# Two maximum tiles in each attention unit, an earlier start, and ten expert buffers

## The edit

- The maximum tiles of a pair are ordered by half of the queries. Each half has its own join, transpose, row `mrow[:, half]`, pair of transfers and semaphore; the scores wait for their half at units 0 and 6. The tiles are placed by `max_tiles(s, u)`: two to a unit from unit 3 of step s - 1 to unit 2 of step s. Pair 0 has half its tiles in step -1 and half in units 0 to 3 of step 0.
- The second half row is sent by SyncE in the next step, between the K and the Q transfers of the pair then in preparation (in steps 6 and 7, where there is none, in front of everything but the weights and v).
- The constant rows of `ops` are set by 30 memsets on GpSimd instead of 16 transfers. The q of pairs 0 and 1 and the centroids are loaded by ScalarE's queue. Pairs 0 and 1 use more PSUM banks, and `hi` is doubled.
- ScalarE copies `ou` and the prepared tiles ahead of the unit's exponentials; `evac_z` and `normalise` come two units later than before; the weight split of GpSimd moves to units 7, 8, 10 and 11. The additions of step 6's last four units move from VectorE to GpSimd.
- In the last stage a tenth buffer `wet` is filled once the logits are there; the combination transposes and `turn(1)` are spread among the expert products; the last unit waits for each of its four transfers by itself.

```diff
-    W_LO = (5, 7, 9, 10)
+    W_LO = (7, 8, 10, 11)
-    NRING = NEARLY + NCK + NWEB
+    NRING = NEARLY + NCK + NWEB + 1
+        def max_tiles(s, u):
+            if s == -1:
+                return [(0, 3 * (u - 4) + j) for j in range(3)] if 4 <= u < 8 else []
+            if s == 0 and u < 4:
+                return [(0, NHM + 3 * u + j) for j in range(3)]
+            if s == 0 and u < 6:
+                return [(1, 3 * (u - 4) + j) for j in range(3)]
+            if 0 <= s < NP - 1 and u >= OFF:
+                return [(s + 1, 2 * (u - OFF) + j) for j in range(2)]
+            if s >= 1 and u < OFF:
+                return [(s, NMAX - 2 * (OFF - u) + j) for j in range(2)]
+            return []
+        def max_row(s, u):
+            if s == -1 and u == 8:
+                return 0, 0
+            if s == 0 and u == 4:
+                return 0, 1
+            if 0 <= s < NP - 1 and u == 9:
+                return s + 1, 0
+            if s >= 1 and u == OFF:
+                return s, 1
+            return None
+        def send_m(eng, m, half):
+            eng.wait_ge(mT_taken, 2 * m + half + 1)
+            for head, row in ((0, 96), (1, 32)):
+                eng.dma_start(ops[row:row + 1, m % OPR, head, Q2, half * HALF:(half + 1) * HALF].bitcast(F32),
+                              mrow[head * TH:(head + 1) * TH, half, :].bitcast(F32)).then_inc(dist_m[m % OPR][half], 16)
...
                         for x_, t1, t2 in ((0, K1, K2), (1, Q1, Q2)):
+                            if s >= 1 and x_ == 1:
+                                send_m(sp, s, 1)
                             sp.wait_ge(hi_ready, 4 * r + 2 * x_ + 2)
...
-                    if u == 0 and head == 0:
-                        pe.wait_ge(dist_m[i % OPR], 32 * (i // OPR + 1))
+                    if kt == 0 and head == 0:
+                        pe.wait_ge(dist_m[i % OPR][h], 32 * (i // OPR + 1))
...
+                for slot in range(OPR):
...
+                        pool.memset(ops[r0:r0 + rows, slot, head, t, :].bitcast(F32), value).then_inc(filled, 1)
...
         def sync_moe(sp):
+            sp.wait_ge(lg_ready, 1)
+            load_ew(sp, NRING - 1)
             for L in range(NRING, len(EW)):
                 sp.wait_ge(ew_used, L - NRING + 1)
                 load_ew(sp, L)
...
+            def layer2(L):
...
+                if L < LAST:
+                    pe.wait_ge(ew_in[L % NRING], 64 * (L // NRING + 1))
...
+                    if L == LAST and f == 0:
+                        pe.wait_ge(last_in[j], 16)
```

More of the change, by code:

```diff
@@ L59, in clustered_attention_rational_ffn_soft_moe @@
     NMAX = 2 * T * 2
+    NHM = NMAX // 2
+    NFILL = 10
     SR = 3
@@ L97, in clustered_attention_rational_ffn_soft_moe @@
         qconst = sb("qconst", [P, 1])
-        x = sb("x", [P, KD, B * S])
+        xs = ExitStack()
+        x = sb("x", [P, KD, B * S], F32, xs)
+        xs.close()
+        hrel = sb("hrel", [P, NG, F2])
+        hT = sb("hT", [P, NG, KF2, P])
+        cT = sb("cT", [3 * SLOTS, NTILE, P], F32R)
+        beside = sb("beside", [P, KD * B * S - NG * F2 - NG * KF2 * P - NTILE * P])
         phi_sb = sb("phi_sb", [P, KD, SLOTS])
@@ L195, in rawbank, with clbank, ohbank, z_off @@
         def rawbank(r, n):
-            return sbank[n] if r == 0 and n < 3 else misc
+            return sbank[n] if r <= 1 and n < 3 else misc
+        def clbank(r, h):
+            return zbank if r == 0 and h == 1 else misc
+        def ohbank(r, h):
+            return obank if r == 0 and h == 1 else misc
+        mxrow = mbank[1][0:T, HALF:HALF + P]
+        OFF = 3
+        def max_tiles(s, u):
[20 more added lines that the diff above has]
+            return None
+        def z_off(g):
+            return 3 if T * g + T + 3 >= UN * (NP - 1) else 5
         cent_in, coef_in, cent_dup_in = sem("cent_in"), sem("coef_in"), sem("cent_dup_in")
-        kq_in = [sem(f"kq_in{i}") for i in range(2)]
+        kq_in = [[sem(f"{x_}_in{i}") for x_ in "kq"] for i in range(2)]
         v_in = [sem(f"v_in{i}") for i in range(3)]
@@ L204, in clustered_attention_rational_ffn_soft_moe @@
         dist_oh = [sem(f"dist_oh{i}") for i in range(OPR)]
-        dist_m = [sem(f"dist_m{i}") for i in range(OPR)]
-        fill_set, filled = sem("fill_set"), sem("filled")
+        dist_m = [[sem(f"dist_m{i}_{h}") for h in range(2)] for i in range(OPR)]
+        filled = sem("filled")
         ident_set, const_set, dve_const, pool_self = sem("ident_set"), sem("const_set"), sem("dve_const"), sem("pool_self")
@@ L230, in clustered_attention_rational_ffn_soft_moe @@
         ew_in = [sem(f"ew_in{i}") for i in range(NRING)]
+        last_in = [sem(f"last_in{j}") for j in range(4)]
         (ew_used, xt_ready, xt_act, xt_dve, lg_ready, lgT_set, pm_set, pmT_ready, rowx_set, lgN_ready, lgN_set, mxb_ready, dsh_set,
@@ L269, in ew_buf @@
                 return wec[:, b_ - NEARLY, :]
-            return web[:, b_ - NEARLY - NCK, :]
+            if b_ < NEARLY + NCK + NWEB:
+                return web[:, b_ - NEARLY - NCK, :]
+            return wet[:, :]
         def load_ew(sp, L, part=range(4)):
@@ L293, in clustered_attention_rational_ffn_soft_moe, with load_x @@
         Q1, Q2, K1, K2 = range(4)
+        def load_x(eng, p, x_):
+            for head in range(2):
+                eng.dma_start(kqn[:, p % 2, x_, :, head, :],
+                              (k_v, q_v)[x_][2 * p + head].rearrange("p (t d) -> p t d", d=D)).then_inc(kq_in[p % 2][x_], 16)
         def steps():
@@ L377, in tensor_moe, with combination_transposed, layer1 @@
             pe.wait_ge(siT_set, 1)
-            def combination_transposed():
+            def combination_transposed(i_):
                 pe.wait_ge(c3_set, 1)
[L382 to L389, removed]
-                pe.wait_ge(ew_in[L % NRING], 64 * (L // NRING + 1))
[L391 to L402, removed]
+                if i_ >= 2:
+                    pe.wait_ge(cT_set, i_ - 1)
+                for c in range(NCH):
+                    last = pe.transpose(bank[5 + i_ % 2][0:96, c * P:(c + 1) * P], c3[:, i_, c, :].bitcast(F32), ident[:, :])
+                last.then_inc(cT_ready, 1)
+            def layer1(L):
+                g, c4 = divmod(L, 4)
+                pe.wait_ge(ew_in[L % NRING], 64 * (L // NRING + 1))
+                w = ew_buf(L).rearrange("p (j n) -> p j n", j=4)
+                for n1 in range(N1):
+                    for j in range(4):
+                        last = pe.matmul(H1[g][n1][32 * j:32 * j + 32, :], siT[:, c4, 4 * g + j, :],
+                                         w[:, j, n1 * DM:(n1 + 1) * DM], start=(c4 == 0), stop=(c4 == 3))
+                last.then_inc(ew_used, 1)
             def turn(g):
@@ L413, in turn @@
                     last.then_inc(hT_ready, 1)
-            pe.wait_ge(cT_set, TH)
[L417 to L427, removed]
+            def layer2(L):
+                g, c4 = divmod(L - 4 * NG, 4)
+                if c4 == 0:
+                    pe.wait_ge(hT_set, 2 * (g + 1))
+                if L < LAST:
+                    pe.wait_ge(ew_in[L % NRING], 64 * (L // NRING + 1))
+                w = ew_buf(L).rearrange("p (j f n) -> p j f n", j=4, n=DM)
+                order = [(f, j) for f in range(2) for j in range(4)] if L < LAST else [(f, j) for j in range(4) for f in range(2)]
+                for f, j in order:
+                    if L == LAST and f == 0:
+                        pe.wait_ge(last_in[j], 16)
+                    last = pe.matmul(bank[5 + g][32 * j:32 * j + 32, :], hT[:, g, 2 * c4 + f, 32 * j:32 * j + 32],
+                                     w[:, j, f, :], start=(c4 == 0 and f == 0), stop=(c4 == 3 and f == 1))
+                last.then_inc(ew_used, 1)
+            layer1(0)
+            layer1(1)
+            combination_transposed(0)
+            layer1(2)
+            combination_transposed(1)
+            layer1(3)
+            layer1(4)
+            turn(0)
+            layer1(5)
+            combination_transposed(2)
+            layer1(6)
+            layer1(7)
+            pe.wait_ge(cT_set, TH)
+            layer2(8)
+            turn(1)
+            for L in range(9, LAST + 1):
+                layer2(L)
             for g in range(NG):
@@ L453, in scalar_moe, with relu @@
             act.copy(sisb[:, :], bank[5][:, :]).then_inc(si_set, 1)
-            for g in range(NG):
+            def relu(g):
                 act.wait_ge(ew_used, 4 * (g + 1))
@@ L457, in scalar_moe, with combination_out @@
                     act.activation(hrel[:, g, n1 * DM:(n1 + 1) * DM], H1[g][n1][:, :], ACT.Relu).then_inc(h1_set, 1)
[L458 to L461, removed]
+            def combination_out(i_):
+                act.wait_ge(cT_ready, i_ + 1)
+                act.copy(cT[:, i_ * NCH:(i_ + 1) * NCH, :],
+                         bank[5 + i_ % 2][0:96, :].rearrange("p (c n) -> p c n", n=P)).then_inc(cT_set, 1)
+            combination_out(0)
+            combination_out(1)
+            relu(0)
```

(178 more changed lines are left out.)

70 lines of the change are left out of this document (29 added, 41 removed).

## The computation

```python
# attention: q, k, v of 2 x 8 heads x 768 x 64; 16 centroids for each head
q_assign = argmax(q_n @ c_n.T);  k_assign = argmax(k_n @ c_n.T)
scores = where(q_assign[:, None] == k_assign[None, :], scale * q @ k.T, -1e9)
attn = exp(scores - scores.max(-1)); attn /= attn.sum(-1) + 1e-9
x = attn @ v                                     # to 1536 x 512
# rational feed-forward, 512 -> 2048 -> 512
h = x @ w_in
x = (P(h) / (Q(h) + 1e-6)) @ w_out
# soft mixture: 8 experts with 4 slots each, 512 -> 1024 -> 512
logits = x @ phi                                 # 1536 x 32
d = softmax over tokens;  slot_input = d.T @ x
slot_out[e] = relu(slot_input[e] @ w1[e]) @ w2[e]
out = (softmax over slots) @ slot_out
```

## The kernel as it stood

| What | Value |
|---|---|
| median of three runs | 671.97 us |
| profiled execution: own time, span | 675.22 us, 673.4 us |
| busy share of the span: TensorE, VectorE, ScalarE, GpSimd | 88%, 69%, 52%, 24% |
| TensorE busy, 0 to 55 us | 28.1 of 55 us |
| TensorE busy, 145 to 175 us | 28.3 of 30 us |
| TensorE busy, 320 to 580 us | 256.1 of 260 us |
| TensorE's named waits, 80 to 265 us | ou 6.4, pmax 2.8, negm 1.0, ohT 0.9, issue 0.3 us |
| first scores of pair 0; of pair 1 | at 57.77 us; at 95.27 us |
| pause of the chain behind the first scores | 3.76 us from 58.78 us, no releaser shown |
| transposes of the row maxima of pairs 2 and 7 | at 121.50 and 289.24 us |
| last stage: share of the 16 transfer engines, 600 to 620 us; 620 to 640 us | 0.27; 1.04 |
| last stage: first matmul on expert weights | at 611.47 us |

### One profiled run, no edit

How to read it: one execution, slowest core, us unless ns; L and a number is a source line. 1 busy time by engine, 2 the same in 40 slices (tenths; PEclk the granted TensorE clock), 3 DMA queues, 4 the chain that set the end, 5 groups by cost and what they waited for, 6 DMA issues and landing times.

```text
span 673.4 us, 8382 instructions
## 1 busy us (share of the span) xinstructions
PE 592.6 (88%) x2885; PEld 389.1 (58%) x2885; DVE 462.8 (69%) x778; ACT 353.2 (52%) x644; POOL 160.8 (24%) x106
## 2 busy tenths in 40 slices
PE   2395999999999998889899999899999999978954
PEld 1143545455555554544688888788888888753311
DVE  4374657575756566646799999999999999852103
ACT  4031565656565565446666666666666666531002
POOL 0020685857575767620000000000000000000000
PEclk9999999999999999989999999999999999999988
DMA  8996949595949292436077777765556755564984
GB/s 183 213 257 164 298 114 281 126 276 131 287 121 281 79 285 70 144 122 253 1 281 281 284 286 291 263 256 189 202 200 230 293 192 188 211 226 169 389 317 187
DMA packets 75882, 145.15 MB, mean 216 GB/s; under 512 B 31968, under 2 KB 42304, under 8 KB 69696
## 3 DMA queue, kind: packets, MB, share of 16 engines
q1 hardware_dynamic: 75840, 144.62, 66.8%
HBM read 101.81 MB, written 19.92 MB: 181 GB/s over the span
## 4 chain that ended last, share of the span: by engine, by line
PE 63%; DVE 19%; ACT 6%; SPq 4%; DMA 4%; issue 3%; DVEq 0%; ACTq 0%
PE bank L693 12%; PE bank L706 12%; PE bank L987 10%; PE bank L973 9%; PE bank L950 7%; DVE pmax L1215 2%; PE bank L398 2%; DVE hd L649 2%; DVE hd L652 2%; DVE gh L646 2%; DVE gl L655 2%; PE bank L906 2%; DVE hw L629 2%; SPq L750 2%; DMA wec<-in_moe_w_dram 2%
## 5 line engine op out<-in xcount | busy, mean ns | idle before, releaser
L1215 DVE TENSOR_REDUCE pmax<-bank 128x1 f32<-128x384 f32 x192 | 102.9, 553 | 76.7 <-PE bank L950 76.0
L1067 ACT ACTIVATE pr<-bank 128x384 f32<-128x384 f32 x192 | 89.9, 489 | 111.1 <-PE bank L973 106.9
L693 PE MATMUL bank<-xhl,wr 128*128 128x512 f32 x576 | 138.3, 389 | 0.1
L693 PEld LDWEIGHTS bank<-xhl,wr 128*128 128x128 f32 x576 | 108.0, 188 | 23.4 <-issue 0.6
L706 PE MATMUL bank<-wr,gh 128*128 128x512 f32 x384 | 118.3, 389 | 0.0
L858 POOL TENSOR_TENSOR psm<-pr,psm 128x768 f32<-128x768 f32 x52 | 94.8, 1824 | 45.9 <-ACT pr L1067 45.9
L973 PE MATMUL bank<-ops 128*128 128x384 f32 x384 | 98.4, 355 | 0.2 <-DMA ops<-mrow 0.2
L950 PE MATMUL bank<-ops 128*128 128x384 f32 x192 | 79.7, 423 | 16.6 <-DVE pmax L1215 6.3
L987 PE MATMUL bank<-pr,vn 128*64 128x384 f32 x384 | 83.5, 513 | 10.2 <-ACT ou L1073 10.2
L706 PEld LDWEIGHTS bank<-wr,gh 128*128 128x128 f32 x384 | 72.1, 188 | 14.9
L973 PEld LDWEIGHTS bank<-ops 128*128 128x128 f32 x384 | 68.3, 192 | 21.0 <-issue 12.6
(11 more groups left out here) (155 smaller groups left out, 653.7 us busy)
## 6 DMA issues: line engine op xcount, KB each, us to landing
wr<-w_kept_dram SPq DMA_DIRECT2D x48, 1024.0 KB, 4.8
w_kept_dram<-wsplit SPq DMA_DIRECT2D x32, 512.0 KB, 4.4
wea<-in_moe_w_dram SPq DMA_DIRECT2D x32, 512.0 KB, 5.8
wec<-in_moe_w_dram SPq DMA_DIRECT2D x24, 512.0 KB, 9.0
ops<-hi SPq DMA_DIRECT2D x48, 192.0 KB, 5.2
wraw<-in_moe_w_in_dram SPq DMA_DIRECT2D x16, 256.0 KB, 5.3
wraw<-in_moe_w_out_dram SPq DMA_DIRECT2D x16, 256.0 KB, 5.5
web<-in_moe_w_dram SPq DMA_DIRECT2D x8, 512.0 KB, 7.4
```

The lines of the kernel that those rows point to most:

```text
L693: last = pe.matmul(hbank[n % HB][:, :], wr[:, n % WR, 0, w_, kd * P:(kd + 1) * P], xhl[:, c, x_, kd, :], start=(i_ == 0), stop=(i_ == len( ...
L1067: act.activation(pr[:, n % PR, head, :], sbank[e % SR][:, 0:HALF], ACT.Exp, scale=SCALE).then_inc(exp_done, 1)
L1215: dve.tensor_reduce(pmax[:, idx // 2, idx % 2:idx % 2 + 1], mbank[n % 2][:, 0:HALF], AX.X, ALU.max).then_inc(mx_taken, 1)
```

## A guess before measuring

TensorE was taken to bound the attention steps, with small transfers before them and expert weights in the last stage as its waits. 13 - 4 + 3 + 8 = 20 us off 672, plus a little overlap: 650 us, range 639 to 661.

## On the chip

Run time went up by 1.0%.

The changed kernel takes 681.25 us in the median (673.38 to 684.85 us), the kernel before 673.25 us beside it (670.56 to 677.47 us; 20 runs of each). The ratio is 1.010, with a 95% interval of 1.0076 to 1.0125: about 1% slower, clear of the noise, and outside the range that was forecast. The ratios here leave out runs in a slower state of the chip (4 of the 20 of the changed kernel), so they are not quotients of the medians. The profiled execution took 676.42 us, near the lower end of the runs; its span is 674.6 us against 673.4 us before, so the trace shows 1.2 of the 8 us.

The account below looks back on a forecast made before the run.

Parts of the forecast that it names:

- minus 13 for an earlier start: Way to the first scores: half the maximum tiles leave it, about 11 us, other changes save 4 us; net minus 13.
- plus 4 and minus 3 for the attention steps: Middle steps: minus 8 from even spacing, plus 12 for the late half row; last two: minus 3, a wait lost.
- minus 8 for the last stage: Last stage: a tenth buffer moves one unit into idle transfer time, minus 5.4; waiting by quarter removes 2.5 us.
- the charge for this late half row: Five attention steps: second half row lands near 20 us, wanted at 16 to 17; 2.5 us each, plus 12.
- strongest way to the other side: Row 7 us late in five steps stalls TensorE and lowers its clock: plus 35, 675 us; slower given 0.05.
- the even spacing of the maximum tiles: Middle attention steps: even spacing should remove most of TensorE's named waits, minus 8 us.
- the displaced tiles: Twelve maximum tiles taken from before the first scores; to return as about 4 us of TensorE work later.
- a shorter pause: The 3.8 us pause following the displaced tiles' work should shrink; no separate size given.
- 4 of the 15 us: Before the first scores: memsets in place of fill transfers, two queues and two more banks, estimated at 4 us.

## Review

### Why the prediction was wrong

The forecast was 650 us, as minus 13 for an earlier start, plus 4 and minus 3 for the attention steps, and minus 8 for the last stage. Measured were 681.25 us, 8 us slower than before.

**The main cause.** The scores of a pair now wait for their row of maxima in two halves, the second at unit 6, the seventh of a step's twelve units. In steps 1 to 5 this half row leaves SyncE's queue behind the eight K transfers of another pair. It lands about 22 us after the step's first scores (107.05 - 84.98 us in step 1), while unit 6 is free for it after 16.4 us. TensorE stands still for 29.6 us in five waits, and runs at half of its clock behind each of them. Sending that half row ahead of the K transfers, with nothing else altered, took the kernel from 681.25 to 643.69 us, 4.2% below the kernel before; the five waits fell to 3.5 us.

**The step that failed** was the charge for this late half row, "2.5 us in each of five steps, plus 12". The mechanism was named, with its right place: the issue of the K transfers was to end 2 to 3 us later than before, and ended 16.3 us into the step (101.27 - 84.98 us; before 110.06 - 95.27 = 14.8 us). The size was wrong in three ways.

- The sum didn't follow its own numbers. A landing near 20 us against a need at 16 to 17 is 3 to 4 us, not 2.5.
- The row's way was put at 2.7 us from its issue to its landing, as read from a row of the kernel before (55.02 to 57.73 us). There the transfer engines had a share of 0.21 (54 to 57.7 us). In the changed kernel the row goes out in a stretch with a share of 1.02, behind weights, v and K, and takes 5.7 us (101.31 to 107.05 us). The waits became 5.2 to 7.0 us, 5.9 us in the mean.
- Lost clock was not in the sum. Behind a wait of 5.75 us the granted clock was 0.50 for 6.4 us. Between the changed kernel and the one with the row moved, TensorE's busy time differs by 7.9 us.

The prediction had this course as its strongest way to the other side: a row 7 us late in five steps, a lower clock, and 675 us. It gave a slower kernel a chance of 0.05, and this is what came.

The wait also feeds itself, which a charge per step can't see: GpSimd idles 12 us in it, then does five additions and four splits in a row, and the next stores, K transfers and row come as late again. Steps took 38.3 us; with the row ahead of K 31.8 us; before they took (289.24 - 121.50) / 5 = 33.5 us. Of the 6.5 us between the first two, 5.4 lie between the stores and the issue of the row.

**What was right.** In the middle steps the even spacing of the maximum tiles was to give 8 us; with the row moved the five steps are 1.7 us shorter each than before, 8.5 us in all. How much of that is the spacing and how much the new order on ScalarE was not separated. The last stage was to give 8 us and gave 8.4, of which 6.7 lie in the expert products, 3.4 of them as shorter waits for weights. The rest is luck: one group of 24 matmuls took 4.4 us before and 2.8 us after, at a granted clock of 0.61 and 1.00, which was not forecast. The early start was to give 15 us at the first scores and 13 after the displaced tiles and a shorter pause; 4 of the 15 us were an estimate from no row. The first scores came 13.0 us earlier, and at the first scores of the next pair 10.3 us were left, since step 0 has a wait of 4.62 us for its own half row that the sum left out.

**What stays open.** The profiled execution of the changed kernel is 4.8 us below its median and the one of the kernel before 2.0 us above, so 6.8 of the 8 us between the medians are in no trace. Putting the last weight split one unit earlier, with the row left behind K, took the median from 681.25 to 673.72 us, and its trace doesn't show by what. The weight traffic beside the row was never taken away, so its share in the row's 5.7 us is not shown. The split of the last stage's gain between the tenth buffer and the wait by quarter wasn't run.

### What to carry to other kernels

When one large dependence is cut into halves, ask for each half what stands in front of it in the queue that sends it: here two transfers of 1.5 KB behind eight transfers of operands for a later pair cost 38 us. Take the flight of a small transfer from a stretch with the traffic that it will meet, not from an idle one, and put the clock behind each new wait into the sum. When a stage's own output sets the start of its next input, a wait repeats in every round, and the cheap cure is the order of the issues.

### What the runs showed that was not expected

- A queue of its own doesn't carry a small transfer past the bulk: in the run with the half row issued by ScalarE, the scores waited for it until 5.5 us after its second issue ended, longer than the 4.3 us behind the K transfers in SyncE's queue (101.31 + 1.48 to 107.09 us). It only left earlier, and the five waits fell from 29.6 to 15.5 us. What helped more was issuing it before the K transfers: with the row ahead of K it went out 11.3 us into the step (97.04 - 85.75 us) instead of 16.3 us, and the scores started 3.9 us after its issue ended (98.57 to 102.47 us).
- Starting the weight stores about 1 us earlier behind the scores of unit 6, with the row left behind K, shortened neither the steps (38.5 against 38.3 us) nor the row's wait (30.8 against 29.6 us in five steps), though the median fell by 7.5 us.
- A row that left at nearly the same point of the step, 11.8 and 11.3 us in, took 7.6 us to its scores with the K transfers beside it and 5.7 us with them behind it (means of five steps).
